# First layer in six groups of 512 columns instead of two of 256 and five of 512

## What was changed

The first layer gets six groups of 512 tokens, as the others have. Units 0 to 3 are all made ahead of the first up projection, two of them (1 and 3) in the banks of y_ps and in y_sb; units 4 to 7 are made in the first group, at steps 4, 6, 8, 10 and 12, and the down projection trails by two steps everywhere. VectorE makes the low parts of weight slices 0 to 2, the key and query products of units 2 and 3, and the inverse's Newton step for units 0 to 3 goes into a part of gate instead of over dec. The loads are put in another order. Of the diff, the parts below are shown in full or cut at a line of "...".

```diff
...
 
-SIZES = ((2, 2, 4, 4, 4, 4, 4), (4, 4, 4, 4, 4, 4), (4, 4, 4, 4, 4, 4), (4, 4, 4, 4, 4, 4))
+SIZES = ((4, 4, 4, 4, 4, 4), (4, 4, 4, 4, 4, 4), (4, 4, 4, 4, 4, 4), (4, 4, 4, 4, 4, 4))
 NMAX = 4 * P
...
 HALVES_FAST = (0, 1, 1, 2, 3)
-FAST_STEPS = (0, 3, 6, 9, 12)
-DEEP = 2
+FAST_STEPS = (4, 6, 8, 10, 12)
+DEEP = 0
 HALF = 32
...
 FIRST = 2
-EARLY = 4
+EARLY = 6
 CAP = 2.0 ** 40
...
 
-    out = {2: 7, 3: 11}
+    out = {}
     for u in range(B, UNITS + 1):
-        out[u] = FT + FAST_STEPS[u - B] if u <= 2 * B else 2 * FT + 4 * (u - 2 * B - 1)
+        out[u] = FAST_STEPS[u - B] if u <= 2 * B else FT + 4 * (u - 2 * B - 1)
     return out
...
         def scores_of(u):
-            return y_sb[:, 0:2].rearrange("p a (b t) -> p a b t", b=PAIRS) if u == 1 else scores
+            return y_sb[:, 0:2].rearrange("p a (b t) -> p a b t", b=PAIRS) if u in (1, 3) else scores
 
         def k_tok_of(u):
-            k = y_sb[:, 2, 0:H * D] if u == 1 else k_tok[:]
+            k = y_sb[:, 2, 0:H * D] if u in (1, 3) else k_tok[:]
             return k.rearrange("p (q a e) -> p q a e", q=PAIRS, a=2)
...
         def banks(u):
-            return (y_ps[1], y_ps[2], y_ps[0]) if u == 1 else (a_ps, b_ps, c_ps)
+            return (y_ps[1], y_ps[2], y_ps[0]) if u in (1, 3) else (a_ps, b_ps, c_ps)
 
         def same_banks_before(u):
-            return 0 if u == 2 else u - 1
+            return u - 2
 
...
 
-            return m in (0, 1, 2, 2 * FT - 2, 2 * FT - 1)
+            return 2 * FT - 2 <= m < 2 * FT
 
...
                 load_v(1)
-                for m in range(4):
+                load_f(2)
+                load_qk(2)
+                load_w(0)
+                load_w(1)
+                load_v(2)
+                load_w(2)
+                load_again(3)
+                for m in range(3, RAW):
                     load_w(m)
-                load_unit(2)
-                for m in range(4, RAW):
-                    load_w(m)
+                load_again(4)
+                load_again(5)
                 for m in range(RAW, RAW + 3):
                     load_w(m)
-                unit_left(0)
-                load_unit(3)
-                load_w(RAW + 3)
-                unit_left(1)
-                load_unit(4)
-                for m in range(RAW + 4, FT):
+                load_again(6)
+                for m in range(RAW + 3, FT):
                     load_w(m)
+            def load_again(u):
+                sp.wait_ge(q_done, u - RING + 1)
+                sp.wait_ge(by_done, u - RING + 1)
+                load_f(u)
+                unit_left(u - RING)
+                load_qk(u)
+                load_v(u)
 
...
 
-            pool.wait_ge(q_done, FIRST)
-            for m in range(EARLY):
-                split_w(m)
+            prep(B, 1)
             for g in LAYER0:
                 for slot in SLOTS:
-                    if g.index == 0:
-                        for m in first_splits(slot):
-                            split_w(m)
                     for u, s in prep_at(g, slot):
...
                         if g.G == 0 and k == 1:
-                            pe.wait_ge(state_done, FIRST)
+                            pe.wait_ge(state_done, B)
                     cw = slice(DM + k * P, DM + (k + 1) * P)
...
                                 pe.wait_ge(xlo_done, B)
+                            elif whole(u - 2):
+                                pe.wait_ge(k_tok_done, u)
                             turn_keys(u)
...
             turn_keys(0)
-            keep_warm(2)
+            keep_warm(1)
+            score_whole(0)
             turn_keys(1)
-            keep_warm(3)
-            score_whole(0)
+            keep_warm(1)
             score_whole(1)
             result_whole(0)
+            increment_whole(0)
             result_whole(1)
+            increment_whole(1)
+            keep_warm(2)
+            main_whole(2)
+            result_whole(2)
+            increment_whole(2)
+            keep_warm(2)
+            main_whole(3)
+            keep_warm(1)
+            result_whole(3)
             up(LAYER0[0], 0)
             up(LAYER0[0], 1)
-            increment_whole(0)
-            increment_whole(1)
+            increment_whole(3)
             flag, hint = first_run(pe, body)
...
                 act.wait_ge(g_done, n + 1)
-                if n >= 4:
-                    act.wait_ge(y_done, n - 3 if g.deep else n - 1)
+                if n >= 2:
+                    act.wait_ge(y_done, n - 1)
                 nc.scalar.activation(g_hi[:, t % 2, g.columns(t)], gate[:, t % 2, 0:g.n], ACT.Copy).then_inc(ghi_done, 1)
...
                     nc.scalar.activation(f, qkf_sb[0:ROWS, j, 2], ACT.Exp, scale=-1.0).then_inc(e_done, 1)
-                    if u < FIRST:
+                    if u < B:
                         act.wait_ge(e_done, u + 1)
...
             prep(1, 2)
+            prep(2, 0)
+            main(0, 1)
             split_w(0)
-            main(0, 1)
+            main(1, 1)
             split_w(1)
-            main(1, 1)
-            split_w(2)
-            split_w(3)
+            prep(2, 2)
             main(0, 2)
             main(1, 2)
+            prep(3, 0)
+            split_w(2)
+            main(2, 1)
+            prep(3, 2)
+            split_w(3)
+            main(2, 2)
+            main(3, 1)
+            split_w(4)
+            main(3, 2)
+            prep(B, 0)
             activate(LAYER0[0], 0)
             log(LAYER0[0], 0)
+            split_w(5)
             activate(LAYER0[0], 1)
...
             log(LAYER0[0], 1)
+            prep(B, 2)
+            prep(B + 1, 0)
             flag, hint = first_run(act, body)
...
                 dve.wait_ge(ghi_done, n + 1)
-                if n >= 4:
-                    dve.wait_ge(y_done, n - 3 if g.deep else n - 1)
+                if n >= 2:
+                    dve.wait_ge(y_done, n - 1)
                 nc.vector.tensor_tensor(g_lo[:, t % 2, g.columns(t)], gate[:, t % 2, 0:g.n],
...
 
-                    if u >= FIRST:
+                    if u >= B:
                         dve.wait_ge(e_done, u + 1)
...
                         dve.wait_ge(inv_done, u - 1)
+                        dve.wait_ge(worst_done, u - 1)
                     for p in range(PAIRS - 1):
...
 
+            def newton_first(u):
+                dve.wait_ge(inv0_done, u + 1)
+                nc.vector.scalar_tensor_tensor(out=newton_of(u), in0=dec[0:ROWS, u % 2], scalar=-1.0, in1=inv[0:ROWS, u % RING],
+                                               op0=ALU.mult, op1=ALU.mult).then_inc(newton, 1)
+            def refine_first(u):
+                f = inv[0:ROWS, u % RING]
+                dve.wait_ge(newton, u + 1)
+                nc.vector.scalar_tensor_tensor(out=f, in0=newton_of(u), scalar=2.0, in1=f, op0=ALU.add,
+                                               op1=ALU.mult).then_inc(inv_done, 1)
+            def newton_of(u):
+                return gate[0:ROWS, u % 2, :].rearrange("p (b t) -> p b t", b=PAIRS)
+            def ends_first(u):
+                if u >= 1:
+                    dve.wait_ge(worst_done, u)
+                dve.tensor_tensor(worst[0:ROWS], worst[0:ROWS], dec[0:ROWS, u % 2, :, P - 1], ALU.max).then_inc(worst_done, 1)
+                dve.wait_ge(inv_done, u + 1)
+                nc.vector.tensor_copy(by[0:ROWS, batch(u)], inv[0:ROWS, u % RING, :, P - 1]).then_inc(by_done, 1)
             def keys(u):
...
                 k = qkf_sb[0:ROWS, j, 1]
-                dve.wait_ge(qk_in[j], 16)
+                dve.wait_ge(qk_in[j], 16 * (u // RING + 1))
                 dve.wait_ge(dec_done, u + 1)
...
             prep_end(0, 1)
-            keys(0)
             prep(1, 1)
             prep_end(1, 1)
+            newton_first(0)
+            keys(0)
+            refine_first(0)
+            queries(0)
+            newton_first(1)
             keys(1)
-            prep(0, 3)
-            prep_end(0, 3)
-            queries(0)
-            prep(1, 3)
-            prep_end(1, 3)
+            refine_first(1)
             queries(1)
             main(0, 1)
+            ends_first(0)
+            prep(2, 1)
+            prep_end(2, 1)
             main(1, 1)
+            ends_first(1)
             main(0, 3)
+            main(0, 2)
+            newton_first(2)
+            keys(2)
+            refine_first(2)
+            queries(2)
             main(1, 3)
+            main(1, 2)
+            prep(3, 1)
+            prep_end(3, 1)
+            main(2, 1)
+            ends_first(2)
+            newton_first(3)
+            keys(3)
+            refine_first(3)
+            queries(3)
+            main(2, 3)
+            main(3, 1)
+            ends_first(3)
+            split_w(0)
+            split_w(1)
+            main(3, 3)
+            main(2, 2)
+            split_w(2)
+            gated(LAYER0[0], 0)
+            main(3, 2)
             split_w(3)
-            gated(LAYER0[0], 0)
-            main(0, 2)
+            split_w(4)
```

(4 more changed lines are left out.)

## What the kernel has to compute

```python
f = 1.0 / (1.0 + np.exp(-f_logit))                 # q, k, v, f_logit: (4, 8, 768, 48)
for t in range(S):
    state = f[:, :, t, :, None] * state + k[:, :, t] (x) v[:, :, t]
    y[:, :, t] = q[:, :, t] . state
x = y as (3072, 384)
h = x @ w_in; g = maximum(h, 0) + log1p(exp(-abs(h))); x = g @ w_out     # 384 -> 2048 -> 384
h = x @ w_in2; g = h if h >= 1, 0 if h <= -1, else (h + 1)**2 / 4; out = g @ w_out2
```

## Baseline

| what | value |
|---|---|
| time of the profiled execution | 892.3 us |
| its span | 890.6 us |
| granted TensorE clock, mean | 0.999 |
| busy over the span: TensorE, VectorE, ScalarE, GpSimd | 872.4, 537.1, 455.5, 69.3 us |
| first up projection starts | 20.55 us |
| VectorE: mean of gate and of g_lo, nearly all 128x512 | 0.607 and 0.652 us |
| VectorE, 20 to 104 us: mean of a product over a unit, 112x512 | 0.69 us |
| VectorE, 20 to 104 us: one x_lo of a half unit | 1.60 us |

### Its profile

The page is one execution under the profiler, slowest core; times in us unless marked ns, Lnnn a source line. Parts: engine busy times, 40 slices in busy tenths (PEclk is TensorE's granted clock), DMA queues, the critical chain, the costliest instruction groups (busy, mean ns, idle before and its releaser), DMA issues.

```text
span 890.6 us, 16947 instructions
## 1 busy us (share of the span) xinstructions
PE 872.4 (98%) x6644; PEld 726.5 (82%) x6644; DVE 537.1 (60%) x982; ACT 455.5 (51%) x882; POOL 69.3 (8%) x61
## 2 busy tenths in 40 slices
PE   7899999999999999999999999999999999999998
PEld 4788888888888888888888888888888888888886
DVE  5989976776667676644365655454554555464544
ACT  5877676666666665755677432332332232332222
POOL 3113211111111111100000100000000000000000
PEclk9999999999999999999999999999999999999999
DMA  8722322112122211500232200200200200200001
GB/s 291 252 88 82 101 71 99 50 39 98 56 84 82 68 50 40 191 1 1 89 89 71 72 1 0 71 1 1 71 1 1 72 1 0 71 1 1 36 0 36
DMA packets 23455, 54.18 MB, mean 61 GB/s; under 512 B 2384, under 2 KB 3920, under 8 KB 23376
## 3 DMA queue, kind: packets, MB, share of 16 engines
q1 hardware_dynamic: 23376, 53.09, 17.9%
HBM read 43.65 MB, written 9.44 MB: 60 GB/s over the span
## 4 chain that ended last, share of the span: by engine, by line
PE 90%; DVE 5%; issue 2%; ACT 1%; DMA 1%; POOL 0%; SPq 0%; DVEq 0%; ACTq 0%; POOLq 0%
PE h_ps L656 15%; PE y_ps L656 14%; PE y_ps L658 14%; PE h_ps L658 14%; PE y_ps L657 14%; PE h_ps L657 14%; PE att_ps L815 1%; PE att_ps L823 1%; PE att_ps L786 1%; PE att_ps L801 1%; DVE dec L1218 1%; PE att_ps L728 1%; DVE g_lo L1184 1%; DMA qkf_sb<-qkf 1%; DVE qkf_sb L1227 1%
## 5 line engine op out<-in xcount | busy, mean ns | idle before, releaser
L1184 DVE TENSOR_TENSOR g_lo<-gate,g_hi 128x512 fp32r<-128x512 f32 (+1 forms) x207 | 135.0, 652 | 303.7 <-ACT g_hi L972 302.9
L656 PE MATMUL h_ps<-x_hi,w_hi 128*128 128x512 f32 (+1 forms) x624 | 238.1, 382 | 6.4 <-DVE gate L1132 5.1
L656 PE MATMUL y_ps<-g_hi,w_hi 128*128 128x512 f32 (+1 forms) x627 | 233.4, 372 | 1.0 <-DVE y_sb L1190 1.0
L657 PE MATMUL y_ps<-g_lo,w_hi 128*128 128x512 f32 (+1 forms) x627 | 233.1, 372 | 0.0
L658 PE MATMUL y_ps<-g_hi,w_lo 128*128 128x512 f32 (+1 forms) x627 | 233.0, 372 | 0.0
L657 PE MATMUL h_ps<-x_lo,w_hi 128*128 128x512 f32 (+1 forms) x624 | 232.6, 373 | 0.0
L658 PE MATMUL h_ps<-x_hi,w_lo 128*128 128x512 f32 (+1 forms) x624 | 232.5, 373 | 0.0
L934 ACT ACTIVATE soft<-h_ps 128x512 f32<-128x512 f32 x95 | 56.8, 598 | 262.9 <-PE h_ps L658 261.8
L656 PEld LDWEIGHTS h_ps<-x_hi,w_hi 128*128 128x128 f32 x624 | 117.3, 188 | 30.7 <-issue 6.9
L656 PEld LDWEIGHTS y_ps<-g_hi,w_hi 128*128 128x128 f32 x627 | 118.1, 188 | 21.9 <-DVE y_sb L1190 1.2
L657 PEld LDWEIGHTS y_ps<-g_lo,w_hi 128*128 128x128 f32 x627 | 118.1, 188 | 20.7
(11 more groups left out here) (108 smaller groups left out, 583.4 us busy)
## 6 DMA issues: line engine op xcount, KB each, us to landing
qkf_sb<-qkf SPq DMA_DIRECT2D x24, 512.0 KB, 4.3
w_raw<-w SPq DMA_DIRECT2D x32, 384.0 KB, 5.4
v_sb<-v SPq DMA_DIRECT2D x24, 304.0 KB, 4.7
qkf_sb<-qkf SPq DMA_DIRECT2D x24, 256.0 KB, 4.1
qkf_sb<-x_mid SPq DMA_DIRECT2D x6, 768.0 KB, 5.6
out<-y_sb SPq DMA_DIRECT2D x16, 256.0 KB, 2.3
x_mid<-y_sb SPq DMA_DIRECT2D x15, 256.0 KB, 2.2
x_mid<-y_sb SPq DMA_DIRECT2D x6, 128.0 KB, 1.8
```

The lines of the kernel that those rows point to most:

```text
L656: nc.tensor.matmul(out_ap, hi1, hi2, start=start, stop=False, skip_group_check=True)
L657: nc.tensor.matmul(out_ap, hi1, lo2, start=False, stop=False, skip_group_check=True)
L1184: nc.vector.tensor_tensor(g_lo[:, t % 2, g.columns(t)], gate[:, t % 2, 0:g.n], g_hi[:, t % 2, g.columns(t)].bitcast(F32), ALU.subtract).th ...
```

## Expected

It took TensorE and VectorE, both nearly full, as the bound: an 84 us stretch starts the next group at 118.5 instead of 117.8 us, and overhanging down projections add 0.9 us. Sum about +1.5 us, 893.8 us, range 888.5 to 898.5 us.

## Timing with the edit

The edit cost 4.1% of the run time.

The changed kernel takes 928.61 us (median of 6 runs, 928.24 to 929.59) against 892.13 us for the kernel before beside it: a ratio of 1.0407, 95% interval 1.0396 to 1.0417. It is 36.5 us slower; 893.8 was forecast, with 898.5 as the upper end. The profiled execution took 928.63 us and its span is 926.9 us.

The account below looks back on a forecast made before the run.

Parts of the forecast that it names:

- the stretch taken at 93% of VectorE: First group, first up projection to second group: VectorE 93% busy makes it 84 us, next group at 118.5 us.
- VectorE's work in the first group: First group: steps 20 us, weight splits 18 us, half units and states about 40 us, 78 us in all.
- the 14 weight splits: VectorE in the first group: 14 weight splits at 1.26 us each, 18 us.
- the low part of x of a half unit: VectorE's work for one unit: the low part takes 0.56 us of about 6.3 us.
- Making units 2 and 3 ahead: Start: two units at about 6.3 us and two weight splits put the first up projection at about 34.5 us.
- the forecast of the other side: First group: larger steps let engines fill gaps, TensorE idles 3 us instead of 8, 889.3 us; faster by over 0.2%: 0.29.
- TensorE's pace at the full clock: TensorE's matmuls: one of 512 columns starts every 0.23 us, three in 0.69 us; merging groups saves 3 us.
- down projections that hang over: Behind the first group: two full down projections hang over instead of three small ones, 0.9 us more.

Follow-up runs that it names:

- the best repaired version tried: The changed kernel with ScalarE's order and the four input repairs, minus the four dummy matmuls ahead of unit 3's keys that keep TensorE busy: 894.03 us.

## Review

### Why the prediction was wrong

**The main cause.** Of the 36.5 us, 18.9 go back when one thing is undone: in the first group ScalarE did its copies for the attention behind the activation of the step. With them ahead of it the changed kernel took 909.75 instead of 928.61 us. The diff touches no line of that loop. It moves the half units from the second group, where the loop puts the copies first, into the first group, where it puts them last. The same order put into the kernel before made that kernel 16.9 us slower, 909.30 us. From the first up projection to the second group the changed kernel took 118.1 us, with the copies ahead 99.5 us: of these 18.6 us TensorE was idle 10.8 us less, and for about as many matmuls it was busy 81.1 us instead of 88.9, its clock 0.95 instead of 0.90.

**The step that failed: the stretch taken at 93% of VectorE.** The forecast added VectorE's work in the first group to 78 us, saw that it had been 91% busy before, and made the stretch 84 us, taking 93% without a reason for more than 91. The work was less than that, 70.8 us; among it, the 14 weight splits took 15.3 us where 18 were put, and the low part of x of a half unit 0.56 us where it had taken 1.60 in the kernel before. But the stretch took 118 us, with VectorE 60% busy. A busy share read from one order of the queues was carried over to another. It was TensorE waiting for VectorE, VectorE for ScalarE and ScalarE for TensorE, in a ring. Late inputs cost the rest: f of unit 8 behind other loads (3.2 us with the two loads swapped), f of units 7 and 8 behind the last weights (3.8 us), the scans of unit 4 behind weight splits (3.0 us), and k in three buffers, free only after a result (3.6 us). Each of these four was taken away on top of the others, and with the order put right they gave back 32.3 us together: 896.26 us, inside the range that was forecast and 2.5 us above its point. That units two steps apart instead of three leave less room for such inputs is argued; no run changed the spacing alone. In that repaired kernel the stretch took 86.4 us, near the 84 us forecast, in part by luck: VectorE worked 74.5 us and not 78, and was 86% busy and not 93%.

**What was right.** Making units 2 and 3 ahead was forecast to move the first up projection to 34.5 us; it came at 33.98 us, 13.4 us later than before, and between 33.5 and 36.1 us in the other versions. That hit was partly luck: the terms as written, 20.55 us and twice 6.3 and 1.26 us, add to 35.7 and not 34.5, the two weight splits took 1.8 us together and not 2.5, and VectorE's idle time of 2.1 us ahead of unit 3's mask stood in no term. (In the forecast of the other side, a start at 34.5 us, 76 us of work, 3 us idle and 0.9 us behind give 888.9 us and not 889.3.) TensorE's pace at the full clock was as forecast: three matmuls of 512 columns in 0.69 us. The change buys a shorter stretch with a later start. In the version of 896.26 us the stretch is some 11 us shorter than in the kernel before (86.4 us against 97.3) and the start 13.6 us later; in the best repaired version tried, 894.03 us, it still loses. Whether the four repairs of inputs would also help the kernel before was not tried.

**The clock was left out of the sum.** The granted clock over the stretch is 0.90, and 0.78 from 84 to 96 us, where TensorE waited 5.05 us; behind that wait matmuls of 512 columns start 0.43 us apart instead of the 0.23 ahead of it, the lower of its two levels, 1.2 GHz. TensorE is busy 88.9 us in the stretch, against 78.4 us in the version of 896.26 us for about as many matmuls and a clock of 0.98: some 10 us, part of which only fills what had been idle. The Trainium skill says the same in "TensorE: Matmul & The Clock Gate", section "HAM oscillation — how this bites in real kernels": gaps of idle time let the clock fall, and work behind them pays. Here the trace agrees, and most of that cost went away together with the waits. How much the fallen clock cost by itself was not separated, since the slower matmuls run partly in time that would have been idle.

**Rivals.** That VectorE was simply too full is refuted for the loss: it idled 47 of 118 us. Whether VectorE's work sets what is left after the repairs is open: VectorE is then 87% busy, and giving three of its weight splits to GpSimd changed nothing (894.79 against 894.03 us) but did not make it less busy either (74.8 against 74.4 us in the stretch). Late loads explain 3.2 us alone, and 10.6 us with the earlier f of units 7 and 8 and k loaded by itself: less than the order. The Trainium skill's "Perfetto Trace Analysis" says in its section "Roofline" that low use of matmul and memory together means stalls and dependencies. From 84 to 96 us TensorE was busy 7.0 of 12 us and the DMA engines 15%, and the trace agrees. Of the 2.3 us behind the stretch, 0.9 us is one more wait of TensorE for ScalarE, for k_tok; for this part 0.9 us was forecast, for down projections that hang over. The rest was not traced.

### What to carry to other kernels

When a change moves work into another iteration or group, read the loop that will carry it on every engine: conditions on the group's index decide the order in the queues, and none of them shows in the diff. A sum of busy times is only a lower bound; before taking a busy share over to a new schedule, follow one item once around all engines and add what stands ahead of it in each queue, in the order of the code. Where steps between items shrink, check that buffers come free early enough too: the operand whose last reader is early (here k) should have a load and a wait of its own. And when the profiles of two versions are compared, cut both at the same event and not at the same time: with an equal stretch, the later start of one version made TensorE look 1.6 us less busy from 34 to 96 us.

### What the runs showed of the hardware

Not expected was how much TensorE's clock adds to waits. In the kernel before with only the order changed, its waits for total, x_lo, gate and k_tok grew by 12 us in all. From its first up projection to the first of 512 columns it was idle 11.6 us longer and, for 1290 matmuls in both, busy 92.2 us instead of 88.9, with a clock of 0.97 instead of 1.00; the kernel lost 16.9 us.

The clock ahead of the first up projection is not the same from one execution to the next. From 22 to 34 us it was 1.00 in the changed kernel and 0.86 in the version with only ScalarE's order put right, which does the same up to there; the first up projection came at 33.98 and 35.42 us. Of two versions without the four dummies that also do the same up to there, one had 0.86 and 33.49 us, the other 0.59 and 36.11 us. What decides it was not found. The times scatter with the clock: over 12 runs of the version without the four dummies, from 892.5 us with a clock over the span of 1.000 to 896.4 us with 0.993, against 891.5 to 893.0 us over 22 runs of the kernel before, with 0.999 to 1.000.

VectorE's instructions can take longer while GpSimd works: beside weight splits on GpSimd three scans took 2.57 us and a TENSOR_SCALAR of 112x512 took 2.06 us, where they took 1.05 and 0.42 us elsewhere in the same execution. Work given to GpSimd is not simply taken off VectorE.
